# Scaling the values by the local scores on ScalarE instead of GpSimd, in an attention and feed-forward kernel

## The edit

GpSimd's two multiplications per step, each over all three chunks and both heads, become twelve ScalarE instructions of 128 x 48: one for each chunk, head and term. Each copies 48 columns of the values with a scale that is read per partition from q. On ScalarE they stand between the copy of the state updates and the copy of psY to x_hi. GpSimd waits for them before it adds the two terms.

```diff
             def values(n, h, par):
 
-                wait(pool, q_done, n + 1)
-                for a in range(2):
-                    nc.gpsimd.tensor_tensor(
-                        vv[:, a, :, :].rearrange("p c (h d) -> p (c h) d", d=D),
-                        rows(V_BEFORE if a else V_NOW, h, par).rearrange("p c (h d) -> p (c h) d", d=D),
-                        q[:, a, :, :].rearrange("p c h -> p (c h)").unsqueeze(2).broadcast_to([P, 2 * HC, D]),
-                        ALU.mult).then_inc(vv_done, 1)
-                wait(pool, vv_done, 2 * n + 2)
+                wait(pool, vv_done, n + 1)
...
+            def values(n, h, par):
+                act.wait_ge(q_done, n + 1)
+                if not isinstance(n, int) or n > 0:
+                    act.wait_ge(vq_done, n)
+                for c in range(HC):
+                    for a in range(2):
+                        src = nat[:, par, h, V_BEFORE if a else V_NOW, c * D2:(c + 1) * D2]
+                        for hd in range(2):
+                            cols = slice(hd * D, (hd + 1) * D)
+                            ins = nc.scalar.activation(vv[:, a, c, cols], src[:, cols], ACT.Copy,
+                                                       scale=q[:, a, c, hd:hd + 1])
+                ins.then_inc(vv_done, 1)
...
+                    if not (last and m == 3):
+                        npar, nh = half((m + 1) % 4)
+                        values(n + 1, nh, npar)
                     evacuate(n, j, par, h)
 
+            values(0, 0, 0)
             with act.Fori(0, GP - 1) as j:
```

## The computation

```python
for t in range(S):                       # B, H, S, D = 2, 8, 768, 48
    cur = np.einsum('bhd,bhe->bhde', u[None] * kt, vt)
    y[:, :, t] = np.einsum('bhd,bhde->bhe', rt, state + cur)
    state = w[None, :, :, None] * state + np.einsum('bhd,bhe->bhde', kt, vt)
...
for e in range(E):                       # 4 experts, 384 -> 1024 -> 384
    out += p[:, e:e + 1] * (np.maximum(x @ w1[e], 0.0) @ w2[e])
...
g = np.where(h > 0.0, h, alpha * (np.exp(np.minimum(h, 0.0)) - 1.0))   # h = x @ w_in, 384 -> 2048
return g @ w_out
```

## Baseline

| what | value |
|---|---|
| time, median of 3 runs (lowest to highest) | 791.16 us (789.93 to 792.85) |
| the profiled execution: time, span | 789.99 us, 788.2 us |
| busy in the span: PE, DVE, ACT, POOL | 730.2, 383.3, 169.6, 202.1 us |
| one step, 110.27 to 120.22 us (9.95 us), busy: PE, DVE, ACT, POOL | 8.15, 9.36, 0.66, 6.43 us |
| a step in which POOL also splits weights, 120.22 to 131.12 us (10.90 us), busy: PE, DVE, ACT, POOL | 8.52, 10.18, 0.62, 7.38 us |
| the stretch 200 to 400 us, busy: PE, DVE, ACT, POOL | 200.00, 61.15, 41.66, 31.68 us |

### One profiled run, no edit

One profiled execution on the slowest core, in us unless ns is written; L12 is line 12 of the kernel. 1 busy time (PEld: TensorE's weight loads), 2 busy tenths in 40 slices (PEclk: granted clock), 3 DMA queues, 4 the chain that ended last, 5 costly groups with the idle time before them and its releaser, 6 DMA issues.

```text
span 788.2 us, 13851 instructions
## 1 busy us (share of the span) xinstructions
PE 730.2 (93%) x5425; PEld 617.4 (78%) x5425; DVE 383.3 (49%) x658; ACT 169.6 (22%) x280; POOL 202.1 (26%) x190
## 2 busy tenths in 40 slices
PE   6777877684999999999999999999999999999998
PEld 3666666573888888888888888888879998999987
DVE  6999999870132341323413224133355545555454
ACT  1101010102111231112311123120333223432221
POOL 5766667653200150002500025000340001600000
PEclk9888888987999999999999999999999999999999
DMA  8633334445200140001300013000140000101011
GB/s 239 216 128 123 121 130 139 113 115 190 102 0 1 37 124 1 0 0 40 120 0 0 0 40 120 0 0 0 40 120 1 1 0 20 60 1 40 0 40 40
DMA packets 18283, 48.47 MB, mean 61 GB/s; under 512 B 2720, under 2 KB 4688, under 8 KB 18128
## 3 DMA queue, kind: packets, MB, share of 16 engines
q1 hardware_dynamic: 18256, 48.10, 19.6%
HBM read 44.53 MB, written 2.38 MB: 60 GB/s over the span
## 4 chain that ended last, share of the span: by engine, by line
PE 75%; DVE 1%; ACT 0%; issue 0%; DVEq 0%
PE psW L711 13%; PE psW L713 13%; PE psW L712 12%; PE psH L713 12%; PE psH L712 12%; PE psH L711 12%; DVE acc L871 1%; DVE gated L866 0%; DVE elu L897 0%; DVE h_lo L901 0%; ACT h_hi L801 0%; DVE acc L911 0%; DVE neg L894 0%; DVEq L911 0%
## 5 line engine op out<-in xcount | busy, mean ns | idle before, releaser
L104 POOL TENSOR_TENSOR w_lo<-raw,w_hi 128x768 fp32r<-128x768 f32 x44 | 83.1, 1903 | 427.9 <-ACT w_hi L779 427.9
L855 DVE SCALAR_TENSOR_TENSOR h_lo<-psH,h_hi 128x512 fp32r<-128x512 f32 x96 | 66.1, 691 | 238.1 <-ACT h_hi L795 238.0
L711 PE MATMUL psH<-x_hi,w_hi 128*128 (+1 forms) x432 | 168.9, 391 | 10.4 <-PEq L131 10.4
L713 PE MATMUL psH<-x_hi,w_lo 128*128 (+1 forms) x432 | 169.5, 392 | 0.0
L712 PE MATMUL psH<-x_lo,w_hi 128*128 (+1 forms) x432 | 169.4, 392 | 0.0
L795 ACT ACTIVATE h_hi<-psH 128x512 fp32r<-128x512 f32 x96 | 57.5, 599 | 294.8 <-PE psH L713 294.8
L711 PE MATMUL psW<-h_hi,w_hi 128*128 128x512 f32 x288 | 112.2, 389 | 0.0
L713 PE MATMUL psW<-h_hi,w_lo 128*128 128x512 f32 x288 | 112.1, 389 | 0.0
L712 PE MATMUL psW<-h_lo,w_hi 128*128 128x512 f32 x288 | 112.0, 389 | 0.0
L711 PEld LDWEIGHTS psH<-x_hi,w_hi 128*128 128x128 f32 x432 | 81.7, 189 | 26.6 <-DMA x_lo<-x_lo 10.6
L713 PEld LDWEIGHTS psH<-x_hi,w_lo 128*128 128x128 f32 x432 | 81.5, 189 | 17.1
(11 more groups left out here) (67 smaller groups left out, 763.6 us busy)
## 6 DMA issues: line engine op xcount, KB each, us to landing
raw<-in_w_units SPq DMA_DIRECT2D x48, 384.0 KB, 3.1
nat<-in_rows SPq DMA_DIRECT2D x16, 432.0 KB, 5.3
vraw<-in_v_l SPq DMA_DIRECT2D x16, 432.0 KB, 3.4
pb<-p_scratch SPq DMA_DIRECT2D x1, 3072.0 KB, 10.7
rT<-in_r_t SPq DMA_DIRECT2D x8, 336.0 KB, 4.3
kT<-in_k_t SPq DMA_DIRECT2D x8, 336.0 KB, 5.8
nat<-in_rows SPq DMA_DIRECT2D x16, 144.0 KB, 6.1
out<-acc SPq DMA_DIRECT2D x12, 192.0 KB, 1.9
```

The lines of the kernel that those rows point to most:

```text
L104: nc.gpsimd.tensor_tensor(lo, src, hi.bitcast(F32), ALU.subtract).then_inc(w_done, 1)
L711: pe.matmul(o, a_hi, b_hi, start=start, stop=False)
L713: return pe.matmul(o, a_lo, b_hi, start=False, stop=stop)
L855: nc.vector.scalar_tensor_tensor(out=h_lo[:, f % RING, :], in0=psH[f % RING][:, 0:TT], scalar=0.0, in1=h_hi[:, f % RING, :].bitcast(F32), ...
```

## Forecast, written ahead of the run

GpSimd's work up to r0, the score mask, queries and dots were taken to set the step period. Growth of roughly 1.6 us (1.4 where GpSimd splits weights) over fifteen steps added 22 us, giving 812 us, range 798 to 823.

## Timing with the edit

Run time went up by 3.2%.

The changed kernel takes 817.36 us (median of 4 runs, 816.61 to 817.73), the kernel before 791.42 us beside it: a ratio of 1.0324, 95% interval 1.0307 to 1.034, slower. The profiled execution has a span of 815.8 us against 788.2 us. The first matmul of the feed-forward starts at 215.78 us and not at 188.37 us, so 27.4 of the 27.6 us were lost ahead of it, in the attention.

What follows compares the result with a forecast made beforehand.

Steps and rivals of the forecast that it cites:

- The chain of the step: Attention step: x_lo at about 3.1 us, keys at 5.2, ending about 8.7 instead of 7.1; step grows roughly 1.6 us.
- The 8.1: Attention step: GpSimd, 1.1 us late, was forecast to end its products at about 8.1 us.
- The slow keys: Attention step: VectorE's six key products need 4.17 us beside GpSimd; six same-shape query products need 1.69 us while GpSimd idles.
- The twelve were sized at 2.5 us: ScalarE scaling stage: twelve 48-column instructions at 0.2 us each, 2.5 us in all; 2.8 us by the skill's pointer-operand cost.
- Worse, the x_hi copy now stands behind them: ScalarE: x_hi follows the twelve, so x_lo waits until about 3.1 us and keys start at 5.2 rather than 2.9.
- The last step: End of attention: feed-forward starts only after it, so nothing hides the loss; no extra time was forecast there.
- The sum: Attention: step growth of roughly 1.6 us, or 1.4 where GpSimd splits weights, over fifteen steps: 22 us.

## Afterwards

### Why the prediction was right, and where it was short

The prediction said 812 us (798 to 823), slower; measured were 817.36 us against 791.42 us. Direction and range held; of the loss, 20.8 us were forecast and 25.9 us came.

**The cause.** Twelve ScalarE instructions take 2.81 us where GpSimd's two took 1.30 us, and the difference is hardly hidden, since this stage stands in a ring of waits that sets the length of a step: the dots (VectorE's reduction of rk to the local scores q), the scaling, vq, GpSimd's products beside VectorE's keys, the queries, the next dots. The mean step grew from 10.44 to 12.05 us, 24.2 us over the fifteen steps. With a constant in place of the scale read from memory the twelve took 1.70 us, the mean step fell by 1.09 us for the 1.11 us saved, and the kernel took 796.24 us. With the scaling left out of the kernel before, it took 776.02 us. So taking the work from GpSimd is worth about 15 us, and putting the stage on ScalarE then costs about 41 us (817.36 less 776.02), with all that its lateness brings.

**The chain of the step was read rightly.** Counted from where GpSimd began to scale, the prediction had x_lo start at 3.1 us, the keys at 5.2, GpSimd's products end at 8.1 and the keys at 8.7, and the step grow by 1.6 us. In a steady step of the changed kernel, counted from the same point (0.89 us after the dots start), these came at 3.2, 5.8, 7.8 and 8.8 us, and the step grew by 1.7 us (11.68 us against 9.95). The 8.1 is a slip: GpSimd's products ended at 6.6 us before, and 1.1 us later is 7.7. Steps in which GpSimd also splits weights grew by about 1.8 us (12.46 against 10.70 us, for one) and not by 1.4.

**The slow keys were read rightly.** The prediction took VectorE's six key products at 4.17 us beside GpSimd, against 1.69 us for the equal query products, as a slowdown. It holds: the same six took 1.72 us where they ran almost alone, about 3 to 3.7 us in the changed kernel, and up to 5.1 us where GpSimd ran beside them throughout. The Trainium skill's SBUF — State Buffer, section "Who interferes with whom", has that a VectorE instruction with two SBUF inputs contends with a GpSimd instruction that reads SBUF. By that the keys must slow down, and x_lo, which has one of its two inputs in PSUM, must not. The trace agrees: x_lo took 0.55 us beside GpSimd's scaling in the kernel before, and 0.55 us where GpSimd stood idle, with x_hi copied first.

**The twelve were sized at 2.5 us and took 2.81 us.** The estimate of 0.2 us each came from a 96-column copy without a scale from memory. The Trainium skill's ScalarE: Activation LUTs, section "What ACT_TABLE_LOAD costs", gives about 93 ns for a pointer operand, and the prediction quoted it with a total of 2.8 us. The trace agrees: 2.81 us with the pointer and 1.70 us without it is 1.11 / 12 = 0.093 us each. The total doesn't follow from the 93 ns alone, which on top of the 2.5 us would make 3.6 us; it is an estimate that also takes in the fixed cost and the overlap of instructions that the same section gives.

**"Worse, the x_hi copy now stands behind them" was not borne out.** The prediction held that ScalarE's copy of psY to x_hi, and with it VectorE's x_lo, would be late, and called that worse than the longer stage. The wait is there (29.9 us of idle VectorE over the sixteen steps, against 2.8 us before), but a late x_lo alone, made by twelve copies that nobody reads, cost 6.8 us: the keys then start late, find GpSimd nearly finished and run fast. A late vq, made by letting GpSimd scale twice, cost 16.5 us. It holds up GpSimd's products and TensorE both, and through TensorE it made x_lo late as well: in five of the fifteen steps the keys started 2.0 us or more later than before, and these steps grew by 1.5 us; in eight in which the keys were not late, steps grew by 0.8 us.

Nor can the two be added up as separate prices. With vq put right and x_lo left late (the twelve unread copies) the mean step was 1.1 us shorter than in the changed kernel. With x_hi put ahead of the twelve the whole changed little (813.34 us, a ratio of 1.0304 with an interval that overlaps the 1.0324 of the change), but in the nine steady steps in which the twelve still began on time the step was 1.2 us shorter than in the changed kernel; in five others the twelve waited 1.3 us or more for TensorE's output. So putting right either one gives back about 1.1 to 1.2 us of the 1.6 us by which a step grew, where it brings no new wait, while either one alone costs 0.5 to 0.8 us: a good part of the loss comes only when both are late.

**The last step was left out.** The sum was over fifteen steps, 22 us by forecast and 24.2 us in the trace, so it was nearly right. The time from the last dots to the feed-forward was put at no change, without a reason. But in the sixteenth step TensorE waits 2.79 us for vq, and the 111 matmuls that follow ran at a granted clock of 0.50 (1.2 GHz), in 8.21 us; before they ran at 1.00 (2.4 GHz), in 5.13 us. With the later start of the output this is 4.4 us more ahead of the feed-forward. It is the largest part of the shortfall; the steps themselves add 2.2 us, and the first dots, which started 1.2 us earlier, take some back.

What stays open: how much of the 25.9 us belongs to the late vq and how much to the late x_lo, since no run has vq late and x_lo on time throughout. TensorE's clock was lower in the changed kernel's steps too (a mean of 0.74 from 13 to 170 us, against 0.84 before), and no run held it and changed the rest. But it was 0.75 with the twelve unread copies and 0.76 with the scaling done twice, and these kernels lost 6.8 and 16.5 us, so this mean alone doesn't order the kernels.

### What to carry to other kernels

Ask what a stage's length is, not which engine has room: ScalarE was busy for 0.66 us of a 9.95 us step, and giving it the scaling still cost 3.2% of the kernel's time, since the next stage waits for the last of twelve short instructions. Before splitting a broadcast multiply into one instruction per scale, multiply the number of instructions by the time of one with its scale read from memory (0.23 us here), and put that against the whole stage that it replaces. When two engines slow each other down, the wait that a trace shows most plainly may be mostly paid back; make each lateness alone and measure it, and look in the trace whether it stayed alone.

### What the runs showed of the hardware that had not been expected

Reading a per-partition scale from memory costs 0.093 us in each ScalarE instruction of 128 x 48, two thirds of what twelve with a constant scale take each (1.70 / 12 = 0.14 us). A TensorE that had idled for 2.79 us at the end of the attention then ran the step's whole remaining output at the lower clock, 8.21 us, 3.1 us more than in the kernel where it had hardly waited: counted from the end of the last dots, the output began 1.3 us later (3.88 us against 2.56 us) and ended 4.4 us later. The length of the wait just ahead doesn't tell the clock by itself: with the scaling done twice TensorE idled 1.99 us there, and the same 111 matmuls ran at 1.00, in 4.63 us; with x_hi copied first it idled 2.55 us and they ran at a mean of 0.72, in 6.15 us; with the scaling left out it hadn't idled there at all, and they ran at a mean of 0.67, in 6.56 us.
